# Starting the last layer's first gather before the last expert has finished: attention, routed experts and a dense layer in one kernel

### What does this kernel compute?

```python
# attention over 4 x 8 heads, 576 positions, 64 wide (top scores kept)
x = attn_out.transpose(0, 2, 1, 3).reshape(2304, 512)
# experts: 8, each 512 -> 1024 -> 512; every token goes to its best two
for e in range(8):
    for k in range(2):
        mask = top2[:, k] == e
        out[mask] += top2_w[mask, k, None] * (np.maximum(x[mask] @ w1[e], 0.0) @ w2[e])
# last layer: 512 -> 2048 -> 512, on all 2304 tokens
h = out @ w_in
return (np.maximum(h, 0.0) + alpha * np.minimum(h, 0.0)) @ w_out
```

### Which lines change?

Three tiles of the last layer (tokens 0 to 383) have ranks under 384 with any expert. The change lays `expert_rows` out in two regions: the first 384 rows of all experts, then the other 256 rows of all. The gathers of the first three tiles read only the first region and wait only for the stores of the three-tile units. They are issued while the last expert's two-tile unit runs; DVE mixes these tiles and PE turns them in that unit's last steps, through `t_ps` and two banks of `y_ps` in place of `h_ps`. The last eight weight chunks of `w_in` are converted in steps 2 to 9 of the last expert in place of 2 to 13. In the last layer the later tiles are turned in steps 5, 7, 9 in place of 1, 3, 5. In the routing, one more GpSimd iota and two more DVE operations compute the row in the new layout.

```diff
@@ constants
+        LAST_CHUNK_AT = (2, 3, 4, 5, 6, 7, 8, 9)
+        TURN_AT = {"ex": (1, 3, 5), "ml": (5, 7, 9)}
+        EARLY = UT[0]
...
+        def to_turn_early(ph, c, nw, fs, last):
+            t = c - (nw * fs - 1)
+            return [t] if ph is ex and last and 0 <= t < EARLY else []
...
+        def turned_tile(ph, tau, t):
+            if ph is ex and isinstance(tau, int) and 0 < tau < UT[0]:
                 return h_ps[:, tau - 1, :].rearrange("p (c n) -> p c n", c=C)
+            if ph is ml and isinstance(tau, int) and 0 < tau < EARLY:
+                return y_ps[:, tau - 1, :].rearrange("p (c n) -> p c n", c=C)
             return t_ps[:, :, :]
@@ PE, turn_tile
+                if ph is ml and isinstance(tau, int) and tau == 0:
+                    pe.wait_ge(ex["x_lo"], E * PT)
+                if ph is ml and isinstance(tau, int) and 0 < tau < EARLY:
+                    pe.wait_ge(ex["y_evac"], E * PT - UT[1])
@@ PE, units (after the second layer of a step)
+                    for t in to_turn_early(ph, c, nw, fs, last):
+                        turn_tile(ml, t, t)
@@ ACT, units
+                    for t in to_turn_early(ph, c, nw, fs, last):
+                        act.wait_ge(ex["h_ready"], i * nsteps + (nw - 1) * fs)
+                        tile_hi(ml, t, t, 0)
...
+                    chunk_at = LAST_CHUNK_AT if last and r == EPB - 1 else CHUNK_AT
@@ DVE, units
+                    for t in to_turn_early(ph, c + 1, nw, fs, last):
+                        mix_tile(t, t)
+                    for t in to_turn_early(ph, c, nw, fs, last):
+                        tile_lo(ml, t, t)
@@ DVE, routing
+            dve.scalar_tensor_tensor(in_tail[:, :, :], ranks, float(HEAD_ROWS), to_tail[:, :, :], ALU.is_ge, ALU.mult).then_inc(dve_step, 1)
...
+            link(dve.tensor_tensor(full(S_["rest"]), in_tail[:, :, :], full(S_["far"]), ALU.add))
@@ GpSimd
-            for s in ex["stored"]:
-                pool.wait_ge(s, 16 * E)
-            pool.wait_ge(ex["turned"], E * PT)
+            pool.wait_ge(routed, 1)
+            pool.wait_ge(ex["stored"][0], 16 * E)
+            pool.wait_ge(ex["turned"], E * PT - UT[1])
+            for tau in range(EARLY):
+                gather_pair(tau, y_heads)
             overfull = pool.value_load(over_flag[0:1, 0:1], min_val=0, max_val=1)
...
+            for j in (0, 1):
+                weights_lo(j, E, region_b)
+            for s in ex["stored"]:
+                pool.wait_ge(s, 16 * E)
+            pool.wait_ge(ex["turned"], E * PT)
+            for tau in range(EARLY, TOK):
+                gather_pair(tau, y_dram)
```

More of the change, by code:

```diff
@@ L39, in build @@
     CAP = PT * P
+    HEAD_ROWS = UT[0] * P
+    TAIL_ROWS = UT[1] * P
     FAR = 8192.0
@@ L50, in build @@
     y_dram = nc.dram_tensor("expert_rows", (E * CAP, DM), F32, kind="Internal").ap()
+    y_heads = y_dram[0:E * HEAD_ROWS, :]
+    y_tails = y_dram[E * HEAD_ROWS:E * CAP, :]
     with ExitStack() as ctx, ExitStack() as attention_only:
@@ L67, in build @@
         over_flag = kept("over_flag", [P, 1], I32)
-        idx = kept("idx", [P, E, PT], I32)
+        idx = kept("idx", [P, E * PT], I32)
         w_logits = kept("w_logits", [P, C, 2 * E])
@@ L141, in build @@
         start = rb("start", [P, TOK, E])
+        to_tail = rb("to_tail", [P, TOK, E])
+        in_tail = rb("in_tail", [P, TOK, E])
         partition_at = rb("partition_at", [P, P])
@@ L196, in build @@
         staged = [sem(f"staged{i}") for i in range(RING)]
-        ROUTE_CONSTS = 9
+        ROUTE_CONSTS = 10
         MLAG = 2
@@ L217, in to_turn @@
             w, f = c // fs, c % fs
-            if c >= nw * fs or (last and w == nw - 1) or f not in (1, 3, 5)[:UT[(w + 1) % 2]]:
+            at = TURN_AT["ex" if ph is ex else "ml"]
+            if c >= nw * fs or (last and w == nw - 1) or f not in at[:UT[(w + 1) % 2]]:
                 return []
-            t = UT[0] * ((w + 1) % 2) + f // 2
-            return [(tiles(i, w + 1) + f // 2, t)]
+            n = at.index(f)
+            return [(tiles(i, w + 1) + n, UT[0] * ((w + 1) % 2) + n)]
+        def to_turn_early(ph, c, nw, fs, last):
+            t = c - (nw * fs - 1)
+            return [t] if ph is ex and last and 0 <= t < EARLY else []
         def run_units(eng, ph, units):
@@ L233, in run_units @@
                 units(ml, TOK // PT, 1, FS2, ml_tiles, True)
-        def turned_tile(tau, t):
-            if isinstance(tau, int) and 0 < tau < UT[0]:
+        def turned_tile(ph, tau, t):
+            if ph is ex and isinstance(tau, int) and 0 < tau < UT[0]:
                 return h_ps[:, tau - 1, :].rearrange("p (c n) -> p c n", c=C)
+            if ph is ml and isinstance(tau, int) and 0 < tau < EARLY:
+                return y_ps[:, tau - 1, :].rearrange("p (c n) -> p c n", c=C)
             return t_ps[:, :, :]
@@ L606, in turn_tile @@
                 for cc in range(C):
-                    mm = pe.transpose(turned_tile(tau, t)[:, cc, :], rows_in[:, t, cc * P:cc * P + P], ident[:, :])
+                    mm = pe.transpose(turned_tile(ph, tau, t)[:, cc, :], rows_in[:, t, cc * P:cc * P + P], ident[:, :])
                 mm.then_inc(ph["turned"], 1)
@@ L690, in _ @@
                     general_pe()
-                for t in range(UT[0]):
-                    turn_tile(ph, t, t)
+                else:
+                    for t in range(UT[0]):
+                        turn_tile(ph, t, t)
                 run_units(pe, ph, units)
@@ L793, in tile_hi @@
                 wait(act, ph["h_ready"], used)
-                act.activation(x_hi[kind][:, :, at * P:at * P + P], turned_tile(tau, t), ACT.Copy).then_inc(ph["x_hi"], 1)
+                act.activation(x_hi[kind][:, :, at * P:at * P + P], turned_tile(ph, tau, t), ACT.Copy).then_inc(ph["x_hi"], 1)
             def units(ph, i, nw, fs, tiles, last):
@@ L810, in units @@
                         tile_hi(ph, tau, t, i * nsteps + w * fs)
+                    for t in to_turn_early(ph, c, nw, fs, last):
+                        act.wait_ge(ex["h_ready"], i * nsteps + (nw - 1) * fs)
+                        tile_hi(ml, t, t, 0)
                     if ph is ml and isinstance(i, int) and i == 0 and c % 2 == 0 and 2 <= c < 2 * NCH - 2:
                         weights_hi(c // 2 + 1, E * NCH, region_b)
-                    if ph is ex and c < nw * fs and c % (2 * fs) in CHUNK_AT:
-                        j = CHUNK_AT.index(c % (2 * fs))
-                        r = c // (2 * fs)
+                    r = c // (2 * fs)
+                    chunk_at = LAST_CHUNK_AT if last and r == EPB - 1 else CHUNK_AT
+                    if ph is ex and c < nw * fs and c % (2 * fs) in chunk_at:
+                        j = chunk_at.index(c % (2 * fs))
                         wait(act, ph["y_used"], i * nsteps + r * 2 * fs)
@@ L827, in units @@
                         if ph is ex:
-                            dst = y_dram.rearrange("(e t p) d -> e p t d", e=E, t=PT)[bass.ds(round_, 1), :, t0:t0 + UT[kind], :]
+                            dst = (y_heads, y_tails)[kind].rearrange("(e t p) d -> e p t d", e=E, t=UT[kind])[bass.ds(round_, 1)]
                             dst = dst.rearrange("e p t d -> p (e t) d")
@@ L848, in _ @@
                         weights_hi(j, E * NCH, region_b)
-                for t in range(UT[0]):
-                    tile_hi(ph, t, t, 0)
+                else:
+                    for t in range(UT[0]):
+                        tile_hi(ph, t, t, 0)
                 run_units(act, ph, units)
@@ L973, in _ @@
             ranks = counts_ps[:, 0:TOK * E].rearrange("p (t e) -> p t e", e=E)
-            link(dve.tensor_scalar(full(S_["far"]), ranks, float(CAP), FAR, ALU.is_ge, ALU.mult))
+            dve.tensor_scalar(full(S_["far"]), ranks, float(CAP), FAR, ALU.is_ge, ALU.mult).then_inc(dve_step, 1)
+            dve.scalar_tensor_tensor(in_tail[:, :, :], ranks, float(HEAD_ROWS), to_tail[:, :, :], ALU.is_ge, ALU.mult).then_inc(dve_step, 1)
+            steps[0] += 2
             link(dve.tensor_tensor(full(S_["tmp"]), ranks, start[:, :, :], ALU.add))
-            link(dve.tensor_tensor(full(S_["row"]), full(S_["tmp"]), full(S_["far"]), ALU.add))
+            link(dve.tensor_tensor(full(S_["rest"]), in_tail[:, :, :], full(S_["far"]), ALU.add))
+            link(dve.tensor_tensor(full(S_["row"]), full(S_["tmp"]), full(S_["rest"]), ALU.add))
             link(dve.tensor_tensor(chosen[:, :, :].rearrange("p (k t) e -> p k (t e)", k=2), picks[:, :, :, :].rearrange("p k t e -> p k (t e)"),
@@ L994, in _ @@
             link(dve.tensor_scalar(idx_f[:, :], sums[:, E * PT:2 * E * PT], float(P), None, ALU.mult))
-            dve.tensor_tensor(idx[:, :, :].rearrange("p e t -> p (e t)"), idx_f[:, :], sums[:, 0:E * PT], ALU.add).then_inc(idx_ready, 1)
+            dve.tensor_tensor(idx[:, :], idx_f[:, :], sums[:, 0:E * PT], ALU.add).then_inc(idx_ready, 1)
             dve.tensor_copy(slot1[:, :], slot_f[:, 0:TOK])
@@ L1020, in tile_lo @@
```

(26 more changed lines are left out.)

### What did one profiled run look like?

The page is one execution under the profiler, slowest core; times in us unless marked ns, Lnnn a source line. Parts: engine busy times, 40 slices in busy tenths (PEclk is TensorE's granted clock), DMA queues, the critical chain, the costliest instruction groups (busy, mean ns, idle before and its releaser), DMA issues.

```text
span 1359.8 us, 22119 instructions
## 1 busy us (share of the span) xinstructions
PE 1276.0 (94%) x7777; PEld 1147.4 (84%) x7777; DVE 652.3 (48%) x1256; ACT 560.0 (41%) x987; POOL 521.3 (38%) x372
## 2 busy tenths in 40 slices
PE   5999999999984799999999999994999999999998
PEld 4999999999842789989999998993999899899897
DVE  7999999999815211212121121114455445545443
ACT  3888888888842232333323333331221112112111
POOL 1777777777831252443434334344341101000000
PEclk9999999999987799999999999996999999999999
DMA  5443434343330332423324233233221102000000
GB/s 119 90 97 96 99 94 100 89 105 89 95 97 0 101 126 92 155 100 119 125 103 143 90 128 129 103 117 124 72 83 55 47 1 70 16 0 23 15 1 24
DMA packets 117483, 113.31 MB, mean 83 GB/s; under 512 B 74736, under 2 KB 84528, under 8 KB 117424
## 3 DMA queue, kind: packets, MB, share of 16 engines
q1 hardware_dynamic: 103552, 77.37, 20.2%
q0 software_dynamic: 6080, 19.93, 4.5%
q10 hardware_dynamic: 7792, 15.21, 3.1%
HBM read 81.90 MB, written 19.92 MB: 75 GB/s over the span
## 4 chain that ended last, share of the span: by engine, by line
PE 80%; DVE 8%; issue 4%; ACT 2%; POOL 2%; DMA 1%; SPq 1%; DVEq 0%; POOLq 0%; ACTq 0%
PE h_ps L629 31%; PE y_ps L647 10%; PE y_ps L646 10%; PE y_ps L648 10%; PE o_acc L516 4%; PE ring L477 3%; PE ring L490 3%; PE ring L478 2%; PE ring L491 2%; DVE k_parts L907 2%; PE t_ps L607 2%; ACT probs L711 1%; DVE neg_max L877 1%; PE logits_t_ps L558 1%; DVE q_lo L905 1%
## 5 line engine op out<-in xcount | busy, mean ns | idle before, releaser
L629 PE MATMUL h_ps<-x_hi,region_a 128*128 128x384 f32 (+1 forms) x1408 | 341.9, 315 | 2.8 <-DVE x_lo L1021 2.8
L1115 POOL TENSOR_TENSOR probs_lo<-probs,probs_hi 128x576 fp32r<-128x576 f32 x160 | 226.2, 1422 | 89.3 <-ACT probs_hi L719 89.1
L629 PEld LDWEIGHTS h_ps<-x_hi,region_a 128*128 128x128 f32 x1408 | 246.0, 189 | 9.2 <-DVE x_lo L1021 3.6
L629 PE MATMUL h_ps<-x_lo,region_a 128*128 128x384 f32 (+1 forms) x704 | 220.3, 313 | 0.0
L1031 DVE SCALAR_TENSOR_TENSOR h_lo<-h_ps,h_hi 128x256 fp32r<-128x256 f32 (+1 forms) x128 | 62.8, 491 | 318.7 <-ACT h_hi L805 318.7
L808 ACT ACTIVATE h_hi<-act_out 128x384 fp32r<-128x384 f32 (+1 forms) x112 | 53.7, 479 | 316.0 <-DVE act_out L1040 316.0
L647 PE MATMUL y_ps<-region_b,h_hi 128*128 128x512 f32 x448 | 176.3, 393 | 0.0
L648 PE MATMUL y_ps<-region_b,h_lo 128*128 128x512 f32 x448 | 176.0, 393 | 0.0
L646 PE MATMUL y_ps<-region_b,h_hi 128*128 128x512 f32 x448 | 175.7, 392 | 0.0
L1101 POOL TENSOR_TENSOR region_b<-stage,region_b 128x1024 fp32r<-128x1024 f32 x40 | 95.7, 2394 | 172.4 <-ACT region_b L700 172.3
L805 ACT ACTIVATE h_hi<-h_ps 128x256 fp32r<-128x256 f32 (+1 forms) x128 | 56.0, 438 | 243.4 <-PE h_ps L629 238.7
(11 more groups left out here) (161 smaller groups left out, 2438.8 us busy)
## 6 DMA issues: line engine op xcount, KB each, us to landing
stage<-in_moe_w SPq DMA_DIRECT2D x56, 512.0 KB, 3.5
expert_rows<-rows_out ACTq DMA_DIRECT2D x8, 768.0 KB, 3.8
q_hi<-q_hi SPq DMA_DIRECT2D x32, 160.0 KB
k_ones<-k_parts SPq DMA_DIRECT2D x32, 160.0 KB
qk_nat<-in_q SPq DMA_DIRECT2D x32, 128.0 KB, 2.7
qk_nat<-in_k SPq DMA_DIRECT2D x32, 128.0 KB, 2.7
v_nat<-in_v SPq DMA_DIRECT2D x16, 256.0 KB, 2.9
early<-in_moe_w SPq DMA_DIRECT2D x16, 256.0 KB, 3.1
```

Of the source, the lines that this page charges most:

```text
L629: mm = pe.matmul(h_ps[:, c % 2, 0:width], wt, x[kind][:, cc, :], start=(n == 0), stop=(n == 3 * C - 1))
L1115: pool.tensor_tensor(probs_lo[:, m % 4, :], probs[:, m % 4, :], probs_hi[:, m % 4, :].bitcast(F32), ALU.subtract).then_inc(lo_done, 1)
```

### What were the times without the change?

| | |
|---|---|
| median of 3 runs | 1363.23 us (1362.61 to 1364.46) |
| profiled execution | 1361.96 us, its span 1359.8 us |
| PE busy | 1276.0 us (94%) |
| granted TensorE clock, mean | 0.975 of full speed |
| `expert_rows` stores, issue to landing | 3.8 us (median of 8) |

### Faster or slower?

Faster: a run takes 1.5% less time than it did.

The changed kernel takes 1341.93 us (median of 4 runs, 1340.40 to 1344.21), the kernel before 1362.92 us beside it (1361.28 to 1364.46). The ratio is 0.9848, with a 95% interval of 0.9829 to 0.9866: 21.0 us less. The profiled execution took 1340.40 us, its span is 1338.7 us; PE is busy for 1271.8 us of it (95%), and the mean granted clock is 0.984.

A forecast was written before the change was run, and what follows sets the result against it. PE was taken to bound this part, with one long pause at the last layer's seam. Gains of 19.6 us (pause) and 1.6 (clock) less 1 of costs made 20, 1343.2 us; forecast 1343.0, range 1340.5 to 1347.5.

The forecast's parts named there:

- The pause was 23.1 us and would shrink to about 3.5 us, 19.6 us gained.: PE's pause between the last expert's second layer (ends 918.9 us) and the last layer's first matmul (942.03), forecast to start near 922.
- The store would go out at 903 us, land after about 4, and the first gather would go at 907.5.: Last three-tile unit's store, issued at 903.60 before, said to go at 903 as its conversion moves ahead; then the first gather.
- From the first gather to the last mix's start about 10 us.: Early tiles' gathers and mixes: 14.1 us before, about 10 without the slow scaling, so the last mix ends near 918.5.
- the slow scaling: One scaling among the gathered tiles' work before the last layer: 4.92 us, ten times the normal, beside GpSimd's work on weights.
- the old 14.1 us: Time from the first gather to the last mix's start in the kernel before, 924.58 to 938.69 us.
- The last unit would not be disturbed.: Last expert's last unit: PE was taken to end it near 918.5 to 918.9 us, as before.
- The slow scaling beside GpSimd's work on weights would only come later.: GpSimd's weight work, which stretched one scaling to 4.92 us, now comes later than the early tiles' mixes; no cost given.
- its 1 us of costs: Costs set against the gain: routing's two small DVE operations, an iota, and ACT's weight conversions, 1 us in all.
- The clock would give back 1.6 us, since a pause of 3 us should not lower it as long.: Last layer's first twelve matmuls took 3.68 us, the next 2.12, partly at the lower clock; 1.6 us expected back.
- The routing's additions and ACT's conversions cost 1 us.: Two small DVE operations and an iota in the routing, plus ACT's conversions just ahead of its first hidden block: 1 us.
- the 0.6 us by which ACT's store went out sooner: Last three-tile unit's store: issued at 903.60 us before, forecast at 903 because the conversion before its eviction moves.
- the total of 20: Forecast sum: 19.6 us from the pause and 1.6 from the clock, less 1 us of costs, 20 us, giving 1343.2 us.

### Why was the prediction right?

The main cause is the one it named, but the start of the last layer came near the forecast because misses cancelled. Before, the last layer's first gather waited for the last expert's last store and went out at 924.58 us, 5.7 us after PE had run out of work. With the rows in two regions it waits only for the last three-tile unit's store and goes out at 907.80, under work that PE has anyway. The stretch from the last expert's last first-layer product to the last layer's first matmul shrank from 27.25 to 8.47 us. That is 18.8 us of the 21.1 us between the spans, and of the 21.0 us between the medians (1362.92 to 1341.93). With the layout put in alone the kernel took 1362.31 us beside 1362.41. With the gathers early but the mixes and turns left behind the unit it took 1348.82 us. So 13.6 us come with the gathers (and the two small edits at the end of this list, which that kernel keeps) and 6.9 us with the mixes and turns inside the unit.

The forecast was 1343.0 us (1340.5 to 1347.5); measured 1341.93. Step by step:

- *The pause was 23.1 us and would shrink to about 3.5 us, 19.6 us gained.* It held to within 1 us: 18.8 us measured. The last layer's start was put near 922 and came at 922.50. (A start at 922 would be a pause of 3.1 us; the sum used 3.5.)
- *The store would go out at 903 us, land after about 4, and the first gather would go at 907.5.* The gather came at 907.80, but by luck. The store went out at 901.91, 1.1 us early, and landed after 5.1 us, because the moved weight chunks let the next weight load start just ahead of it. With the chunks in their old steps the same store landed after 3.7 us.
- *From the first gather to the last mix's start about 10 us.* This term was too small: 11.7 us measured (907.80 to 919.52). The forecast took the slow scaling out of the old 14.1 us and left no room for the last gather's own landing. Where ACT was not late (next step) it was still 11.0 and 11.2 us: the six gathers go out over 6.3 to 6.4 us, the last one lands 4.1 to 4.3 us after its issue, and a scaling of 0.5 follows.
- *The last unit would not be disturbed.* This step missed. The sum took PE's unit to end when it did before. In fact ACT made its last high part of the expert 2.4 us after its input was ready (916.47, where PE had finished it at 914.03; before, the delay was 0.1 us), DVE's second mix queued behind it, and PE waited 1.29 us before its second turn. The last mix ended at 920.27, not 918.5, and the unit at 920.59, not 918.9. The cause of ACT's delay stays open. The same operation was 0.1 us late in the three kernels whose gathers had not yet gone out or had just begun. In the four where six gathers were going out it was 2.4 us late (the changed kernel), 2.1 (with the later tiles turned in the old steps), 1.1 (with the mixes and turns behind the unit) and 0.3 (with GpSimd's conversions made small). The gathers may play a part, but this wasn't tried by itself.
- *The slow scaling beside GpSimd's work on weights would only come later.* It did come later, but it wasn't free. GpSimd's two conversions now run beside DVE's first low part of the last layer, which took 2.31 us where 0.55 is normal, and PE waited 1.45 us. With those conversions cut to 32 of 1024 columns it took 0.55 us and the wait was gone; that kernel's time, 1341.54 us, can't be told from 1341.93, so the gain is shown in the trace alone. The forecast had no price for it; its 1 us of costs was for the routing and ACT's conversions. The Trainium skill, in "SBUF — State Buffer", section "Who interferes with whom", says that a DVE instruction with two SBUF inputs contends with a GpSimd instruction that reads SBUF, while one with at most one SBUF input, outside the two-port modes, does not. The trace agrees: the operation just before, with one input in PSUM, began while GpSimd worked and took its usual 0.56 us.
- *The clock would give back 1.6 us, since a pause of 3 us should not lower it as long.* The gain came in the profiled execution: the first twelve matmuls took 3.68 us before, and 24 took 4.45 after. The reason given for it did not hold, so this was partly luck. In the changed kernel 1.9 us lay between the last unit's last product and the last layer's first matmul, with the last turn in them. In the kernel with the small conversions it was 3.0 us, the granted clock over the next 4 us was 0.59, and 36 matmuls took 8.15 us in place of 6.5: about as much lost as behind the old pause of 23.1 us. With 2.2 us the clock stayed at 1.00 in one kernel (chunks converted late) and was 0.60 over 4 us in another (later tiles turned in the old steps).
- *The routing's additions and ACT's conversions cost 1 us.* The additions cost nothing that can be measured in the time, 1362.31 against 1362.41 us with the layout alone, though PE's longest wait in the routing grew from 8.4 to 8.8 us. ACT's conversions ended at 926.13, just as ACT's next input was ready at 926.10.
- *Not in the sum:* two small edits that carry much. With the last weight chunks in their old steps GpSimd was busy until 913.2 us, and the kernel took 1347.23 us, 5.3 more. With the last layer's later tiles turned in steps 1, 3 and 5 again, PE waited 8.2 us for the fourth tile's gather, and the kernel took 1354.53 us, 12.6 more. The forecast named the first edit only for the 0.6 us by which ACT's store went out sooner, and did not price the second. The second also removed the 1.5 us of waits before turns that the kernel before had in the last layer. The measured terms are 18.8 for the pause, 1.6 for the clock and 1.5 for those waits, less 1.45 lost to GpSimd: 20.4 us, and 0.75 us stood between the two executions before the seam. The two unpriced terms cancel, and the 1 us of costs that was not paid covers the 0.8 us by which the pause fell short: the total of 20 is near for these reasons too.

### What carries over to other kernels?

A wait at the seam of two stages is worth its full length, plus what the lowered clock costs behind it, when the bottleneck engine idles in it; look for the smallest part of the data that the next stage's first tiles need, and lay it out so that they can wait for that part alone. Then follow everything that shares an engine with the moved work. Here the gather's start hung on GpSimd's last conversion as much as on the store, and the next tile behind the early ones had to be wanted later; either edit forgotten takes back 5 to 13 of 21 us. An edit that frees a buffer sooner also starts the next load sooner: here that load delayed the very store that the gather waits for, by 1.4 us. Work that was harmless inside the old pause (GpSimd beside DVE) runs beside critical operations once the pause is gone.

### What did the runs show of the hardware?

- DVE beside GpSimd: a scaling of 128x512 took 4.92 us against 0.48, a 128x384 subtraction 2.31 against 0.55, and a mix 2.72 against 0.75, each with a GpSimd subtraction of 128x1024 running. Each of the three ended 0.3 to 0.6 us after GpSimd's pair of subtractions did (936.88 and 936.58, 930.41 and 929.99, 927.64 and 927.09): it looks like an operation that waits for GpSimd and then runs, and the scaling waited out two in a row. The first case stood in the rows of before; that it would move on to whatever DVE does next was the surprise.
- PE's clock behind a few short waits differs between nearly equal kernels. In the changed kernel PE waited 1.29 us before its second turn and 1.47 us before the last layer, and the clock stayed at 2.4 GHz. With GpSimd's conversions made small it waited 0.27, 0.89 and 1.47 us, and the clock was at 1.2 GHz for most of the first 4 us of the last layer (0.59 granted): 36 matmuls took 8.15 us in place of 6.5.
- A store of 768 KB landed 3.6 to 6.0 us after its issue. It took 3.6 to 4.2 us in the three kernels where a weight load of 512 KB started behind it, and 4.8 to 6.0 in the four where the load started ahead of it.
- ACT started one operation 2.4 us after its input was ready, for no reason that the rows show.
